# Expert search inside the FFN loop: counts over four token tiles per matmul, partial counts combined by ScalarE and VectorE

## The edit

In the searches with r at least 1, passes 2 to 5 use `by_four`. Two groups of token tiles (16 and 8) replace two halves of 12. A matmul takes the weight columns from tile t on and, as moving data, the tests of tiles t, t+4, t+8 and t+12 side by side (31 or 32 columns each): eight matmuls, of 124 or 128 columns (four) and 62 or 64 columns (four), replace 24 of 31 or 32. The wanted counts then lie in four blocks, at partitions 0, 32, 64 and 96 and at four column places. ScalarE copies three of them to `quarters` on partitions 0 to 7, and VectorE adds the four and then makes the test against the capacity. Two copies of the 64-row tail (`x2_hi`, `x2_lo`) go from VectorE to ScalarE, and VectorE's `x2_part(0)` goes one step later, to stand with `x2_part(1)`. Pass 4's spread stands in the middle of the value matmuls of f = 0, pass 5's count between gate and value of f = 1, its spread behind them, the ranks behind `rows_out(0)` at f = 2, and slots, one-hot rows, token ids and `compact` one step later.

```diff
--- before.py
+++ after.py
@@ -606,7 +606,9 @@
     LEVELS = [slice(1, 64)] * 2 + [slice(1, 32)] * (NPASS - 3) + [slice(0, 32)]
     WARM = 22
 
-    SPREAD, CAND_SUM, CAND_BELOW = 64, 128, 192
+    SPREAD, CAND_SUM, CAND_BELOW, QUAD = 64, 128, 192, 256
+
+    FOURS = (slice(0, 16), slice(16, 24))
     ident, ones_bf, low_neg, iota_row, ids = (const[n] for n in ("ident", "ones_bf", "low_neg", "iota_row", "ids"))
     ident_bf, digits, e_rank, zeros, bounds = (const[n] for n in ("ident_bf", "digits", "e_rank", "zeros", "bounds"))
 
@@ -641,6 +643,9 @@
     theta = kept("theta", [P, NB], I32)
     full = kept("full", [P, NB], BF16)
     n_full = kept("n_full", [P, 1], BF16)
+
+    quarters = kept("quarters", [P, 3, 32], F32)
+    total = kept("total", [P, 32], F32)
     digit = kept("digit", [P, 1], I32)
 
     weighed = kept("weighed", [P, 32, E], BF16)
@@ -690,6 +695,10 @@
     psOut = [ctx.enter_context(nc.psum_tensor(f"psOut{n}", [P, 512], F32)) for n in range(TT)]
     psR = ctx.enter_context(nc.psum_tensor("psR", [P, 512], F32))
 
+    def by_four(r, n):
+
+        return n >= 2 and not (isinstance(r, int) and r == 0)
+
     def x_bank(p, a):
 
         return psOut[a] if isinstance(p, int) and p == 0 else psR
@@ -704,10 +713,13 @@
     xt_done, x_hi_ready, x_lo_ready = sem("xt2_done"), sem("x_hi_ready"), sem("x_lo_ready")
     h_done, h_hi_ready, h_lo_ready = sem("h_done"), sem("h_hi_ready"), sem("h_lo_ready")
     tail_moved, tail_summed, tail_low = sem("tail_moved"), sem("tail_summed"), sem("tail_low")
+    tail_ready = sem("tail_ready")
     f2_done, x2_hi_ready, x2_lo_ready = sem("f2_done"), sem("x2_hi_ready"), sem("x2_lo_ready")
     g_done, v_done, sig_ready, prod_ready = sem("g_done"), sem("v_done"), sem("sig_ready"), sem("prod_ready")
     tile_done = sem("tile_done")
     landed = sem("landed")
+    quad_chain = sem("quad_chain")
+    quarters_ready = sem("quarters_ready")
     act_set, tabled = sem("act_set"), sem("tabled")
     p_hi_ready, p_lo_ready, out_done, y_ready = sem("p_hi_ready"), sem("p_lo_ready"), sem("out_done"), sem("y_ready")
 
@@ -925,9 +937,10 @@
                 link(r, dve.tensor_scalar(levels, thr_tab[:, n, LEVELS[n]], digit_of(r)[:, 0:1], base[:, 0:1], ALU.bitwise_or,
                                           ALU.bitwise_xor))
             for half in halves:
-                ts = slice(half * NT // 2, (half + 1) * NT // 2)
-                dve.tensor_tensor(above[:, ts, LEVELS[n]], best[:, ts].unsqueeze(2).to_broadcast([P, NT // 2, w]),
-                                  levels.bitcast(F32).unsqueeze(1).to_broadcast([P, NT // 2, w]),
+                ts = FOURS[half] if by_four(r, n) else slice(half * NT // 2, (half + 1) * NT // 2)
+                nt = ts.stop - ts.start
+                dve.tensor_tensor(above[:, ts, LEVELS[n]], best[:, ts].unsqueeze(2).to_broadcast([P, nt, w]),
+                                  levels.bitcast(F32).unsqueeze(1).to_broadcast([P, nt, w]),
                                   ALU.is_ge).then_inc(above_ready, 1)
             if n > 0:
 
@@ -940,6 +953,18 @@
         def count_full(r, n):
 
             dve.wait_ge(count_done, r * NPASS + n + 1)
+            if by_four(r, n):
+                w = LEVELS[n].stop - LEVELS[n].start
+                dve.wait_ge(quarters_ready, (r - 1) * (NPASS - 2) + n - 1)
+                dve.tensor_tensor(total[0:E, 0:w], psR[0:E, QUAD:QUAD + w], quarters[0:E, 0, 0:w], ALU.add).then_inc(quad_chain, 1)
+                dve.tensor_tensor(quarters[0:E, 1, 0:w], quarters[0:E, 1, 0:w], quarters[0:E, 2, 0:w], ALU.add).then_inc(quad_chain, 1)
+                sums = 3 * ((r - 1) * (NPASS - 2) + n - 2)
+                dve.wait_ge(quad_chain, sums + 2)
+                dve.tensor_tensor(total[0:E, 0:w], total[0:E, 0:w], quarters[0:E, 1, 0:w], ALU.add).then_inc(quad_chain, 1)
+                dve.wait_ge(quad_chain, sums + 3)
+                dve.tensor_scalar(full[0:E, LEVELS[n]], total[0:E, 0:w], CAP - 0.5, None, ALU.is_ge, ALU.add,
+                                  accum_out=n_full[0:E, :]).then_inc(n_full_ready, 1)
+                return
             dve.tensor_scalar(full[:, LEVELS[n]], psR[:, LEVELS[n]], CAP - 0.5, None, ALU.is_ge, ALU.add,
                               accum_out=n_full[:, :]).then_inc(n_full_ready, 1)
 
@@ -1058,16 +1083,10 @@
             dve.tensor_tensor(ps[0][0:TAIL, 0:CAP], ps[0][0:TAIL, 0:CAP], prod[0:TAIL, 0, :], ALU.add).then_inc(tail_summed, 1)
 
         def x2_part(p, q):
-            if q == 0:
-                tail_sum(p)
             dve.wait_ge(x2_hi_ready, 3 * p + q + 1)
             if q == 0:
-
-                dve.tensor_copy(x2_hi[TAIL:P, 2, :], x2_hi[0:TAIL, 2, :].bitcast(F32))
                 dve.tensor_tensor(x2_lo[0:TAIL, 2, :], ps[0][0:TAIL, 0:CAP], x2_hi[0:TAIL, 2, :].bitcast(F32),
                                   ALU.subtract).then_inc(tail_low, 1)
-                dve.wait_ge(tail_low, p + 1)
-                dve.tensor_copy(x2_lo[TAIL:P, 2, :], x2_lo[0:TAIL, 2, :].bitcast(F32)).then_inc(x2_lo_ready, 1)
             else:
                 dve.tensor_tensor(x2_lo[:, q - 1, :], ps[q][:, 0:CAP], x2_hi[:, q - 1, :].bitcast(F32),
                                   ALU.subtract).then_inc(x2_lo_ready, 1)
@@ -1101,12 +1120,12 @@
                         thresholds(r, n)
                     if n == NPASS:
                         members(r) if more is True else remaining(r)
-                    if n == NPASS + 1:
+                    if n == NPASS + 2:
                         slots(r)
-                    if n in (NPASS + 2, NPASS + 3):
+                    if n in (NPASS + 3, NPASS + 4):
                         for part in range(HOT // 2):
-                            one_hot(r, (n - NPASS - 2) * HOT // 2 + part)
-                    if n == NPASS + 4:
+                            one_hot(r, (n - NPASS - 3) * HOT // 2 + part)
+                    if n == NPASS + 5:
                         token_ids(r)
                     if more is True and n in (NPASS + 6, NPASS + 7):
                         choose_all(r + 1, n - NPASS - 6)
@@ -1122,8 +1141,11 @@
                     split_lo(dve, p, n_expert - 1)
             for j in range(3):
                 early(n)
-                if j > 0:
-                    x2_part(p, j - 1)
+                if j == 1:
+                    tail_sum(p)
+                if j == 2:
+                    x2_part(p, 0)
+                    x2_part(p, 1)
                 late(n)
                 n += 1
             x2_part(p, 2)
@@ -1204,6 +1226,22 @@
                 act.wait_ge(f2_done, 3 * p + q + 1)
                 act.activation(x2_hi[:, q - 1, :], ps[q][:, 0:CAP], ACT.Copy).then_inc(x2_hi_ready, 1)
 
+        def gather_quarters(r, n):
+
+            act.wait_ge(count_done, r * NPASS + n + 1)
+            act.wait_ge(n_full_ready, r * NPASS + n)
+            w = LEVELS[n].stop - LEVELS[n].start
+            for k in range(1, 4):
+                ins = act.activation(quarters[0:E, k - 1, 0:w], psR[32 * k:32 * k + E, QUAD + k * w:QUAD + (k + 1) * w], ACT.Copy)
+            ins.then_inc(quarters_ready, 1)
+
+        def tail_twice(p):
+
+            act.wait_ge(x2_hi_ready, 3 * p + 1)
+            act.activation(x2_hi[TAIL:P, 2, :], x2_hi[0:TAIL, 2, :].bitcast(F32), ACT.Copy)
+            act.wait_ge(tail_low, p + 1)
+            act.activation(x2_lo[TAIL:P, 2, :], x2_lo[0:TAIL, 2, :].bitcast(F32), ACT.Copy).then_inc(tail_ready, 1)
+
         def sigmoid(p, f):
             s = f % 2
             act.wait_ge(g_done, M2 * p + f + 1)
@@ -1244,10 +1282,20 @@
                 if isinstance(p, int) and p == 0 and m == 3:
                     weights(p, n_expert - 1)
             keep_ids(p)
-            for j in range(3):
-                x2_part(p, j)
+            if more is True:
+                gather_quarters(r, 2)
+            x2_part(p, 0)
+            x2_part(p, 1)
+            if more is True:
+                gather_quarters(r, 3)
+            tail_twice(p)
+            x2_part(p, 2)
+            if more is True:
+                gather_quarters(r, 4)
             for f in range(M2):
                 sigmoid(p, f)
+                if more is True and f == 0:
+                    gather_quarters(r, 5)
                 product_part(p, f)
                 if more and 4 <= f < 4 + n_expert:
                     weights(r, f - 4)
@@ -1318,6 +1366,20 @@
     def tensor(pe):
         def count(r, n):
             pe.wait_ge(pref_ready, r + 3)
+            if by_four(r, n):
+                w = LEVELS[n].stop - LEVELS[n].start
+
+
+                for part, fours in enumerate(FOURS):
+                    pe.wait_ge(above_ready, 2 * (r * NPASS + n) + part + 1)
+                    k = (fours.stop - fours.start) // 4
+                    tests = above[:, fours, LEVELS[n]].rearrange("p (k j) w -> p j k w", j=4)
+                    for j in range(4):
+                        t = fours.start + j
```

(43 more changed lines are left out.)

## The computation

```python
def _moe_ref(x, w_gate, w1, w2):          # N=3072, D=320, E=8, F=1024
    cap = N // E
    flat = (x @ w_gate).flatten()
    order = np.argsort(-flat)
    for idx in order:
        tok, e = int(idx) // E, int(idx) % E
        if assigned[tok] >= 0 or counts[e] >= cap:
            continue
        assigned[tok] = e
        counts[e] += 1
    for e in range(E):
        mask = assigned == e
        out[mask] = np.maximum(x[mask] @ w1[e], 0.0) @ w2[e]

def _moe2_ref(x, w_gate, w_val, w_out):   # d_ff = 1536
    gate = 1.0 / (1.0 + np.exp(-(x @ w_gate)))
    return gate * (x @ w_val) @ w_out
```

## The kernel as it stood

| | value |
|---|---|
| device time, median of 3 runs | 851.45 us (851.18 to 851.89) |
| the profiled execution | 852.19 us, span 850.3 us |
| PE (matmul) busy | 804.5 us, 95% of the span |
| PEld (weight load) busy | 764.7 us, 90% |
| DVE busy | 543.1 us, 64% |
| ACT busy | 294.6 us, 35% |
| mean granted TensorE clock | 0.978 |
| share of the chain that ended last | PE 81%, DVE 9%, issue 2% |

### Its profile

The page is one execution under the profiler, slowest core; times in us unless marked ns, Lnnn a source line. Parts: engine busy times, 40 slices in busy tenths (PEclk is TensorE's granted clock), DMA queues, the critical chain, the costliest instruction groups (busy, mean ns, idle before and its releaser), DMA issues.

```text
span 850.3 us, 17703 instructions
## 1 busy us (share of the span) xinstructions
PE 804.5 (95%) x6511; PEld 764.7 (90%) x6511; DVE 543.1 (64%) x1410; ACT 294.6 (35%) x554; POOL 124.5 (15%) x154
## 2 busy tenths in 40 slices
PE   6999999954899999999999999999999999999996
PEld 3899998942789999998999899989999999999996
DVE  7888888878767656746764676567656743753321
ACT  5555545422323421441253134213421442343222
POOL 3323334334001010100011010101010100101001
PEclk9999999965999999999999999999999999999999
DMA  7787878334204101300130023003101300320000
GB/s 134 153 172 151 170 151 175 82 103 131 82 7 120 39 25 50 101 15 23 49 114 24 0 68 96 23 6 119 39 23 49 99 15 24 92 74 24 1 1 24
DMA packets 126883, 60.54 MB, mean 71 GB/s; under 512 B 106544, under 2 KB 120112, under 8 KB 126832
## 3 DMA queue, kind: packets, MB, share of 16 engines
q1 hardware_dynamic: 124144, 51.21, 25.1%
q0 software_dynamic: 2688, 8.65, 2.9%
HBM read 50.80 MB, written 9.04 MB: 70 GB/s over the span
## 4 chain that ended last, share of the span: by engine, by line
PE 81%; DVE 9%; issue 2%; DMA 1%; ACT 1%; SPq 1%; POOL 0%; POOLq 0%; DVEq 0%; ACTq 0%
PE ps L1366 41%; PE psOut L1433 14%; PE ps L1410 8%; PE psR L1325 4%; PE psI L491 3%; PE psS L480 2%; PE psJ L497 2%; PE psT L462 1%; PE psX L522 1%; DVE prob L284 1%; PE psR L1354 1%; DVE shared L929 1%; PE psE L472 1%; DVE C L301 1%; DVE neg L307 1%
## 5 line engine op out<-in xcount | busy, mean ns | idle before, releaser
L1366 PE MATMUL ps<-x_hi,Wgv 128*128 128x384 f32 x960 | 280.6, 342 | 0.7 <-DVE x_lo L1072 0.7
L1366 PE MATMUL ps<-x_lo,Wgv 128*128 128x384 f32 x576 | 193.6, 336 | 0.0
L1366 PEld LDWEIGHTS ps<-x_hi,Wgv 128*128 128x128 f32 x960 | 176.6, 188 | 1.3 <-DVE x_lo L1072 1.3
L1433 PE MATMUL psOut<-Wo,h_hi 128*128 128x320 f32 x564 | 125.2, 308 | 0.0
L1222 ACT ACTIVATE h_hi<-ps 128x384 fp32r<-128x384 f32 x96 | 47.2, 492 | 184.1 <-DVE ps L1079 184.1
L1366 PEld LDWEIGHTS ps<-x_lo,Wgv 128*128 128x128 f32 x576 | 108.3, 188 | 0.0
L1433 PEld LDWEIGHTS psOut<-Wo,h_hi 128*128 128x128 f32 x564 | 96.9, 188 | 0.0
L1410 PE MATMUL ps<-h_hi,W 128*128 128x384 f32 x320 | 93.9, 346 | 0.0
L1079 DVE TENSOR_TENSOR ps<-results,ps 128x384 f32<-128x384 f32 x96 | 54.0, 562 | 52.9 <-PE ps L1366 49.7
L1433 PE MATMUL psOut<-Wo,h_lo 128*128 128x320 f32 x282 | 87.1, 309 | 0.0
L1366 PE MATMUL ps<-x_hi,W 128*128 128x384 f32 x310 | 85.3, 339 | 0.0
(11 more groups left out here) (218 smaller groups left out, 1294.4 us busy)
## 6 DMA issues: line engine op xcount, KB each, us to landing
raw<-in_moe_w_dram SPq DMA_DIRECT2D x15, 512.0 KB, 4.3
raw<-in_moe_w_dram SPq DMA_DIRECT2D x16, 480.0 KB, 3.8
raw<-in_moe_w_dram SPq DMA_DIRECT2D x16, 256.0 KB, 3.8
q_raw<-in_q_dram SPq DMA_DIRECT2D x24, 160.0 KB, 2.7
k_raw<-in_k_dram SPq DMA_DIRECT2D x24, 160.0 KB, 3.3
v_aug<-in_v_dram SPq DMA_DIRECT2D x24, 160.0 KB, 3.5
o_raw<-in_o_gate_dram SPq DMA_DIRECT2D x24, 160.0 KB, 3.6
x_dram<-x_sb SPq DMA_DIRECT2D x24, 160.0 KB, 2.5
```

The costliest lines, as they stand in the source:

```text
L1366: ins = pe.matmul(out_ap, parts(w, cols), x[:, a, :], start=(k == 0), stop=(k == len(passes) - 1))
L1433: ins = pe.matmul(psOut[t][:, 0:DM], x[:, PS + s, cols], Wo[:, f, w, :], start=(f == 0 and n == 0), stop=(f == M2 - 1 and n == 2))
```

## On the chip

Run time went down by 1.2%.

The changed kernel takes 840.88 us (median of 4 runs, 839.46 to 841.25) against 851.32 us for the kernel before (4 runs), a ratio of 0.9876 with a 95% interval of 0.9861 to 0.9891: 10.4 us less. The profiled execution took 839.46 us, with a span of 837.7 us and a mean granted clock of 0.977 (0.978 before).

The account below looks back on a forecast made before the run. The prediction took TensorE to bound the kernel. From 851.5 us, 6.0 us off for counts and 2.4 us for pass 3's wait, less 1.8 us of new waits, made 6.6 us less: 845.0 us, between 840.5 and 849.5 us.

Parts of the forecast that it names:

- TensorE sets the pace: In one expert's stretch of 81.00 us TensorE is busy 80.39 us, so TensorE time taken away is saved absent new waits.
- 24 counts at 0.25 us less, 6.0 us: Four counts in each of six searches: each holds TensorE 0.34 us instead of 0.59 us, saving 6.0 us.
- The price model: Count matmuls on TensorE: about 25 ns each at 24 per count, 57 ns for 124 columns, 28 ns for 62.
- The wait before pass 3's count, 0.4 us per expert, 2.4 us: Moving the tail mostly relieves the 0.93 us wait, new VectorE sums take part back: 2.4 us saved in six experts.
- New waits, 0.3 us per expert, 1.8 us: Count to spread gets ScalarE copies and VectorE additions, about 1.2 us, in gaps of about 2 us: 1.8 us lost.
- The sum: Whole kernel: 6.0 + 2.4 - 1.8, or 6.6 us less.
- The way in which it could have been slower: At 24 spreads, 0.5 us waiting each, 12 us, without pass 3 relief: about 857.5 us; chance of slower 0.07.

## Review

### Why the prediction was right in its range, and its gain too small by more than a third

The forecast was 845.0 us (6.6 us less than 851.45 us), between 840.5 and 849.5 us; 840.88 us was measured against 851.32 us, 10.4 us less. The direction held, and the range by only 0.4 us; one of the four runs, at 839.46 us, lies outside it. One term of the sum was mis-sized, and another had the right size in part by luck.

**The main cause.** The gain has two sources in TensorE's stream, in each of the six experts beside which a search runs: four counts that take about 0.26 us less each (0.33 us instead of 0.59 us in pass 2), and a wait before the count of pass 3 that is nearly gone (0.20 us, of which 0.16 us is usual, instead of 0.93 us). An expert takes 78.04 us instead of 79.70 us. A spread is the one small matmul behind each count; from its result VectorE makes the next tests. With only the tail's copies and first low part moved off VectorE's way between spread and tests, the kernel took 846.3 us (0.9931 of before); with four-tile counting and everything but that, 859.9 us (1.0092 of before); with both, 840.9 us (0.9876). So the smaller counts pay only together with the moved tail: on top of it they take off another 0.55% (0.9931 to 0.9876), and without it the kernel gets slower by 0.9%.

**TensorE sets the pace: right.** It was busy for 80.39 of 81.00 us before at full clock, and after the change for 78.01 of 78.01 us. Every saving per expert is found again in the experts' length.

**24 counts at 0.25 us less, 6.0 us: right in mechanism, 0.5 us small.** The four counts of an expert held TensorE for 0.59, 0.76, 0.60 and 0.61 us, and hold it for 0.33, 0.43, 0.33 and 0.32 us. In passes 2, 4 and 5 that is 0.26, 0.27 and 0.29 us less; with 0.26 us for pass 3, where a wait for its second group of tests is mixed in, it is 1.08 us per expert, 6.5 us in six. The price model, columns at 0.46 ns with a floor of some 25 ns per matmul, was borne out by a kernel with two tiles per matmul: a count of 12 matmuls of 62 columns took 0.34 us, nearly the same as eight of 124 and 62, and the kernel took 839.6 us. The Trainium skill says it in "TensorE: Matmul & The Clock Gate", section "Wait — 56ns, not 53.3ns?": start-to-start never drops below about 25 ns, however few the columns. This case's trace agrees: 24 matmuls of 31 columns in 0.59 us are 24.6 ns each, for 31 columns that would stream in 14 ns at 0.46 ns. Each count matmul has a weight load of its own in front of it, so these numbers show the floor for the pair; which of the two sets it was not tested.

**The wait before pass 3's count, 0.4 us per expert, 2.4 us: mis-sized, it was 0.80 us, 4.8 us.** This is the step that failed. The idle time before that count fell from 0.93 to 0.20 us, and inside the count another 0.07 us of waiting went (0.17 to 0.10 us). The prediction let the sums, 0.6 us more on VectorE, take back about half of the relief that moving the tail gives. But those sums run before the spread, in time that TensorE spends on its own matmuls: the sums were done at 390.93, the tail sum at 392.12, against a spread at 391.52, so they pushed the next digit by only about 0.3 us; and TensorE came to the count only 1.76 us after the spread (391.52 to 393.28). A late link in a chain costs what it lies beyond the moment at which the waiting engine arrives, not its whole length. With the 24-tile counts kept and only the tail moved, the full relief was seen: 0.94 us per expert.

**New waits, 0.3 us per expert, 1.8 us: right in size, not in place, so in part luck.** The prediction expected them before the spreads, from a way from count to spread that is 1.2 us longer. The way from count to result grew by 0.96 us, from 1.01 us (394.76 to 395.77) to 1.97 us. Yet the spreads of passes 2 and 4 find their numbers ready, and pass 3's just so. New are 0.18 us in the gate matmuls of f = 0, which now come 0.27 us sooner to the last low part of x2, and 0.11 us before the spread of pass 5. The lines of the timeline after the change:

```profile
398.35 0.56 DVE L1091 TENSOR_TENSOR x_lo<-ps,x_hi 128x384 fp32r<-128x384 f32 x1 [0.63 <-ACT x_hi L1227]
...
398.96 0.19 PEld L1430 LDWEIGHTS ps<-x_hi,Wgv 128*128 128x128 f32 x1 [0.18 <-DVE x_lo L1091]
...
404.44 0.10 PEld L1393 LDWEIGHTS psR<-weighed,n_full 128*128 128x128 bf16 x1 [0.27 <-DVE full L965]
```

Only 0.11 of the 0.29 us stand before a spread. The later places of the last two spreads and the last count do a little: with these three put back alone, an expert takes 0.22 us more (78.26 us) and the kernel took 842.4 us, which the noise does not part from 840.9 us.

**The sum.** 1.08 + 0.80 - 0.29 = 1.59 us per expert, 9.5 us in six, against 1.66 us and 10.0 us by the experts' lengths, and 10.4 us by the medians. What the later places of the slots, the one-hot rows, the ranks and `compact` do was not measured by itself.

**The way in which it could have been slower** was named as spreads that wait, 12 us in all, and 857.5 us. That did not come: before the spreads of passes 2 to 5 TensorE idles 0.34 us at most (beside the first expert), of which 0.16 us is usual. A slower kernel is near all the same, but by another wait: with the tail part left on VectorE in its old place, TensorE stands 2.25 us before pass 3's count and, beside four of the six experts, then runs 3.4 us at about half clock.

### What to carry to other kernels

Small matmuls have a floor (here 25 ns, each with its weight load), so put more columns into each until their own time reaches it; here two tiles of 31 columns per matmul gave as much as four. Before a helper's result takes a longer way over other engines, look for what stands in their queues between that result and TensorE's next need of it, and move that first: here it made 19 us of difference (859.9 against 840.9 us), of which about 6 us were falls of the clock behind the wait. Count a longer chain only by what it lies beyond the arrival of the engine that waits.

### What the hardware showed that was not expected

In the kernel with four-tile counts and the tail part left at its old place, TensorE waits about 2.25 us (between weight loads; 1.93 us between matmuls) before the count of pass 3 beside each of the six experts. Beside four of them the granted clock then was 0.5, that is 1.2 GHz instead of 2.4 GHz, for about 3.4 us of the busy matmuls behind the wait; beside the first and the sixth it stayed at 1.00. The windows view of the 5 us from the end of the wait on, one line per expert (the number behind the busy times is the granted clock), and the wait beside the sixth:

```profile
241.20:246.20 5.00, 4.94 (x40) 4.60 (x41) 2.86 (x13) 1.05 (x4) 0.00 (x0) 1.00 0.00 0
321.30:326.30 5.00, 4.97 (x25) 4.57 (x26) 2.81 (x12) 0.57 (x3) 0.00 (x0) 0.66 0.00 0
402.90:407.90 5.00, 4.97 (x25) 4.56 (x26) 3.03 (x13) 0.57 (x3) 0.00 (x0) 0.66 0.00 0
484.50:489.50 5.00, 4.91 (x25) 4.51 (x26) 3.08 (x14) 0.57 (x3) 0.00 (x0) 0.66 0.00 0
566.20:571.20 5.00, 4.98 (x25) 4.57 (x26) 3.02 (x13) 0.57 (x3) 0.00 (x0) 0.66 0.00 0
647.80:652.80 5.00, 4.92 (x39) 4.51 (x40) 2.98 (x14) 0.94 (x4) 0.00 (x0) 1.00 0.00 0
...
647.88 0.50 PEld L1381 LDWEIGHTS psR<-shared,pref 128*128 128x128 bf16 x8 [2.25 <-DVE shared L942]
```

In the kernel before, a wait of 0.93 us at the same place was followed by a clock of 1.00:

```profile
399.00:401.00 2.00, 1.39 (x28) 0.98 (x27) 1.44 (x6) 0.43 (x1) 0.00 (x0) 1.00 0.00 0
401.00:403.00 2.00, 2.00 (x13) 1.84 (x13) 0.93 (x5) 0.00 (x0) 0.00 (x0) 1.00 0.00 0
403.00:405.00 2.00, 2.00 (x22) 1.84 (x21) 1.28 (x4) 0.08 (x1) 0.00 (x0) 1.00 0.00 0
```

An expert with such a fall took 81.64 us and the sixth, without one, 80.07 us (in the kernel before the sixth took 79.70 us like the others), so the fall costs 1.57 us. The cost of a wait therefore does not grow evenly with its length: against the kernel before, whose counts take 1.15 us more per expert, a wait 1.32 us longer cost 3.1 us beside four experts (81.64 - 79.70 + 1.15) and 1.5 us beside the sixth (80.07 - 79.70 + 1.15), other new waits included. Why the same wait was followed by a fall beside some experts and not beside others stays open.
